# A score head in quadrants: one wide matmul split around four single blocks, and narrow tiles moved to the low rows

## The edit

In heads 9 to 31 the upper half of tile 4 becomes two matmuls of 256 keys, the first put ahead of the last four single blocks. In heads 0 to 8 three of the single blocks come first and two come between the narrow tiles, and the lower halves of tiles 2 and 1 are read from the LOW rows, where they were read from the HIGH ones; the upper half of tile 2 is cut at key 192, no longer at 256. `wide_scores` counts the added matmul for those who wait.

```diff
--- before.py
+++ after.py
@@ -369,6 +369,10 @@
         MADE = {4: 1, 3: 3, 1: 3, 2: 4, OWN: 5}
         SCORES = 5
 
+        def wide_scores(n):
+
+            return SCORES * (n + 1) + max(n - H, 0)
+
         def score_of(n, t):
             flat = psum.rearrange("p a n -> p (a n)")
             if t == 0:
@@ -549,7 +553,7 @@
             def load_qk(n):
                 if n >= QS:
 
-                    sp.wait_ge(scored_wide, SCORES * (n - QS + 1))
+                    sp.wait_ge(scored_wide, wide_scores(n - QS))
                     sp.wait_ge(scored_narrow, SCORES * (n - QS + 1))
                     sp.wait_ge(scored_own, n - QS + 1)
                 if n == 0:
@@ -1041,7 +1045,7 @@
                 if t == 0:
                     dve.wait_ge(scored_own, n + 1)
                 else:
-                    dve.wait_ge(scored_wide if t in WIDE else scored_narrow, SCORES * (n + 1))
+                    dve.wait_ge(scored_wide if t in WIDE else scored_narrow, wide_scores(n) if t in WIDE else SCORES * (n + 1))
                 if n >= 2 and AT[t] == 0:
                     dve.wait_ge(exped, NT * (n - 1))
                 dve.tensor_reduce(neg_max[r, s, AT[t]:AT[t] + 1], score_of(n, t), AX_X, ALU.max,
@@ -1355,20 +1359,22 @@
                     seen(n, 3, HIGH, 0).then_inc(scored_wide, 1)
                     seen(n, 3, HIGH, 1).then_inc(scored_wide, 1)
                     seen(n, 4, HIGH, 1, start=512, end=KEYS[4]).then_inc(scored_wide, 1)
-                    own_turned(n - 2, 0, NT)
+                    own_turned(n - 2, 0, 3)
                     if n >= 1:
                         pe.wait_ge(exped, NT * n)
-                    seen(n, 2, HIGH, 0).then_inc(scored_narrow, 1)
-                    seen(n, 2, LOW, 1, end=256).then_inc(scored_narrow, 1)
-                    seen(n, 1, HIGH, 0).then_inc(scored_narrow, 1)
-                    seen(n, 2, LOW, 1, start=256).then_inc(scored_narrow, 1)
+                    seen(n, 2, LOW, 1, end=192).then_inc(scored_narrow, 1)
+                    seen(n, 2, LOW, 0).then_inc(scored_narrow, 1)
+                    own_turned(n - 2, 3, NT)
+                    seen(n, 2, LOW, 1, start=192).then_inc(scored_narrow, 1)
+                    seen(n, 1, LOW, 0).then_inc(scored_narrow, 1)
                     seen(n, 1, LOW, 1).then_inc(scored_narrow, 1)
                     return
                 own_turned(n - 2, 0, 1)
                 seen(n, 2, HIGH, 1, end=288).then_inc(scored_narrow, 1)
                 seen(n, 2, LOW, 0).then_inc(scored_narrow, 1)
+                seen(n, 4, LOW, 1, end=256).then_inc(scored_wide, 1)
                 own_turned(n - 2, 1, NT)
-                seen(n, 4, LOW, 1).then_inc(scored_wide, 1)
+                seen(n, 4, LOW, 1, start=256).then_inc(scored_wide, 1)
                 seen(n, 4, LOW, 0).then_inc(scored_wide, 1)
                 seen(n, 3, HIGH, 0).then_inc(scored_wide, 1)
                 seen(n, 3, HIGH, 1).then_inc(scored_wide, 1)
```

## What the kernel has to compute

```python
scores = scale * np.matmul(q, k.transpose(0, 1, 3, 2))       # per head 576 x 576, inner width 64
mask = block_i >= block_j                                    # blocks of 64
attn = exp(where(mask, scores, -1e9) - max) / sum
x = attn @ v
h = relu(x @ w_in); u, v = halves(h)
x = (u * (w_spatial @ norm(v) + b)) @ w_out
out = x + relu(norm(x) * g @ w_ch1) @ w_ch2
```

## Baseline

| what | value |
|---|---|
| time, median of 3 runs | 770.31 us (770.19 to 771.09) |
| the profiled execution's own time | 770.7 us |
| its span | 768.9 us |
| PE busy | 758.6 us (99%), 5163 matmul records |
| DVE, ACT, POOL busy | 474.2, 365.4, 388.8 us |
| score matmuls (L1318) | 64.2 us busy, 704 records |
| granted tensor clock | full in all 40 slices |

### Its profile

The page is one execution under the profiler, slowest core; times in us unless marked ns, Lnnn a source line. Parts: engine busy times, 40 slices in busy tenths (PEclk is TensorE's granted clock), DMA queues, the critical chain, the costliest instruction groups (busy, mean ns, idle before and its releaser), DMA issues.

```text
span 768.9 us, 14302 instructions
## 1 busy us (share of the span) xinstructions
PE 758.6 (99%) x5163; PEld 666.5 (87%) x5163; DVE 474.2 (62%) x963; ACT 365.4 (48%) x970; POOL 388.8 (51%) x508
## 2 busy tenths in 40 slices
PE   8999999999999999999999999999999999999998
PEld 6777998779987898889888988989888898889886
DVE  6776655375544846267777666887566687444435
ACT  5886765365554656242543433444332354333331
POOL 4886855334542434223465554665545556554641
PEclk9999999999999999999999999999999999999999
DMA  7453421412224110141543211003100001300002
GB/s 240 153 182 124 149 78 48 133 53 68 68 75 132 65 48 2 42 137 55 170 141 101 69 55 56 29 1 123 55 28 2 1 0 63 103 1 1 0 1 83
DMA packets 38293, 56.40 MB, mean 73 GB/s; under 512 B 3152, under 2 KB 20560, under 8 KB 38224
## 3 DMA queue, kind: packets, MB, share of 16 engines
q1 hardware_dynamic: 38224, 55.49, 22.3%
HBM read 46.04 MB, written 9.44 MB: 72 GB/s over the span
## 4 chain that ended last, share of the span: by engine, by line
PE 94%; POOL 2%; DVE 1%; ACT 1%; issue 1%; DMA 1%; SPq 0%; POOLq 0%; ACTq 0%; DVEq 0%
PE psum L1428 25%; PE psum L1429 25%; PE psum L1427 25%; PE psum L1318 6%; PE psum L1389 4%; PE psum L1408 3%; PE psum L1413 2%; PE psum L1508 1%; POOL probs L703 1%; PE psum L1337 1%; ACT probs L817 1%; DMA qk_raw<-qk 1%; PE psum L1462 1%; PE psum L1460 1%; PE psum L1479 0%
## 5 line engine op out<-in xcount | busy, mean ns | idle before, releaser
L771 POOL TENSOR_TENSOR wp_r<-block,wp_r 128x256 fp32r<-128x256 f32 x168 | 133.8, 803 | 168.2 <-ACT wp_r L951 166.0
L1222 DVE TENSOR_TENSOR sums<-psum,sums 128x384 f32<-128x384 f32 x216 | 113.6, 554 | 105.9 <-PE psum L1429 105.1
L979 ACT ACTIVATE h_r<-sums 128x384 fp32r<-128x384 f32 x96 | 50.5, 526 | 228.9 <-PE psum L1429 119.1
L703 POOL TENSOR_SCALAR probs<-probs,row_inv 128x64 f32<-128x64 f32 (+4 forms) x160 | 87.5, 568 | 101.6 <-DVE row_inv L1058 101.6
L1429 PE MATMUL psum<-w_r,h_r 128*128 128x512 f32 x288 | 114.2, 397 | 0.0
L1428 PE MATMUL psum<-w_r,h_r 128*128 128x512 f32 x288 | 113.7, 395 | 0.0
L1427 PE MATMUL psum<-operand,wp_r 128*128 128x384 f32 x336 | 113.2, 337 | 0.2 <-DVE sums L1222 0.2
L1428 PE MATMUL psum<-operand,wp_r 128*128 128x384 f32 x336 | 113.0, 336 | 0.0
L1429 PE MATMUL psum<-operand,wp_r 128*128 128x384 f32 x336 | 112.4, 334 | 0.0
L1427 PE MATMUL psum<-w_r,h_r 128*128 128x512 f32 x288 | 111.9, 389 | 0.0
L1047 DVE TENSOR_REDUCE neg_max<-psum 64x1 f32<-64x64 f32 (+4 forms) x160 | 71.6, 486 | 49.7 <-PE psum L1318 48.9
(11 more groups left out here) (123 smaller groups left out, 1605.7 us busy)
## 6 DMA issues: line engine op xcount, KB each, us to landing
qk_raw<-qk SPq DMA_DIRECT2D x31, 576.0 KB, 4.5
block<-w_ch SPq DMA_DIRECT2D x32, 256.0 KB, 3.8
y_res<-y_scratch SPq DMA_DIRECT2D x18, 256.0 KB, 3.5
out<-y_res SPq DMA_DIRECT2D x18, 256.0 KB, 2.0
v_raw<-vN SPq DMA_DIRECT2D x16, 256.0 KB, 2.7
y_scratch<-mix_buf SPq DMA_DIRECT2D x16, 256.0 KB, 2.1
y_ring<-y_scratch SPq DMA_DIRECT2D x16, 256.0 KB, 2.7
w_raw<-w_in SPq DMA_DIRECT2D x8, 256.0 KB, 5.1
```

The costliest lines, as they stand in the source:

```text
L703: pool.tensor_scalar(probs[:, n % 2, c], probs[:, n % 2, c], row_inv[:, n % 2, AT[t]:AT[t] + 1], 1.0, ALU.mult, ALU.mult).then_inc(normed, 1)
L771: pool.tensor_tensor(wp_lo[:, n % WP], w1[i % BLOCKS][:, WEIGHT[j]], wp_hi[:, n % WP].bitcast(F32), ALU.subtract).then_inc(wp_lo_done, 1)
L1222: dve.tensor_tensor(dst, product_bank(i, j), other, ALU.add).then_inc(c_summed, 1)
```

## On the chip

New time over old: 0.9933, so faster.

The changed kernel takes 765.63 us (764.90 to 765.73, four runs); the kernel before, run beside it, 770.70 us (770.19 to 771.09). The ratio is 0.9933, 95% interval 0.9915 to 0.9950: 5.1 us less. The forecast was 768.5 us, range 766.0 to 771.5: the direction was right, the gain was nearly three times the 1.8 us that were forecast, and the time fell out of the range.

A forecast was written before the change was run, and what follows sets the result against it. The prediction took the matrix engine to bound the kernel, 758.6 us busy of 768.9. From 770.3 us it took 1.6 us for the late heads and 0.2 us for batch one: 768.5 us, range 766.0 to 771.5.

The forecast's parts named there:

- What bounds the kernel, and where: Whole kernel: matrix engine bound, 758.6 us busy of 768.9; late heads' gain, 1.6 us, all on the path, without idle time.
- The idle time: Late heads' score piece: low rows idle 0.12 us a head while four single blocks pass on the high rows.
- the sum: Late head's score piece: low rows 1.41 us, high rows 1.47 without waits, so some 0.38 of 1.85 us is lost.
- The price of one more matmul: Late heads: the added matmul with its weight load eats a third to half of 0.12 us, leaving 0.06 to 0.08.
- The rival by the number of passes: Late heads bound by 32 passes of 58 ns: added matmul costs 0.12 us a head, total 773.3 us; chance of slower 0.18.
- Batch one: Heads 2 to 8: blocks and narrow tiles at best 0.18 us shorter a head, counted as 0.2 us for all seven.
- The waits I took for batch one's: Batch one: the engine waits for others, 2.4 us of ten idle, so only 0.2 us gain was counted.

The follow-up runs named there:

- the first part of the change alone: Only batch one changed against the kernel before (blocks spread, narrow tiles' lower halves on the low rows), late heads as before: 770.68 us against 771.43, ratio 0.9991.

## Afterwards

### Why the prediction was wrong

**The main cause of the gain.** Each late head's score piece (heads 9 to 31; from its first score matmul to the first matmul of the attention output) takes 1.594 us where it took 1.852, in 22 heads 5.66 us together; the span fell by 5.1. With the late part of the change alone the ratio was 0.9933, that of the whole change. The 0.257 us are, but for 0.01, the time in which one quarter of the array, low rows and high outputs, had nothing to do: it had finished the head's first 64-column score 0.16 us after the head's start, and its next work, tile 4's upper half, started after 0.41 us, because four single blocks for another quarter stood ahead of it in the program. Now 256 of its columns stand ahead of the blocks and start after 0.16 us.

**What bounds the kernel, and where: right.** I said that the late heads' score pieces lie on the path and that the tensor engine has no idle time there. In 60 to 300 us it was busy 240.00 of 240 us before and after, and nearly all that a piece lost the kernel lost. One head fewer gains than I said, 22 and not 23: head 12 has no single blocks, and its piece stayed at 1.56 us.

**The idle time: the step that failed.** The prediction took the low rows as one stream at 0.45 ns a column and pass, and counted the 64 + 256 columns ahead of tile 4's upper half as 0.29 us of work, so that only 0.12 us of the 0.41 were idle. But the 256 columns belong to the other quarter of these rows; the quarter that matters had only the 64. And the 0.45 ns was read off matmuls of another data type: their operands are written as fp32r, and each leaves one record. A 256-column fp32 pass on a quarter takes 0.22 us (in the changed kernel the two passes of the first half start at 139.20 and 139.42 us), 0.86 ns a column. That is the rate of fp32 and not of the quarter: 128-column fp32 passes start 0.11 us apart on a quarter (140.33 and 140.43 us in the changed kernel) and on the whole array (12.12 and 12.23 us in the kernel before, the transposes). Two quarters of the same rows do not share it: with the lower halves of the narrow tiles put on the low rows, 1,984 columns against 1,216, batch one's piece was 2.14 to 2.23 us in five of six heads against 2.20, and the moved 256 columns ran while the other quarter of the same rows was at work. Counting four quarters at 0.86 ns gives about the same total as two halves at 0.45 (1.43 us for the fullest quarter, 832 columns, against 1.47), which is why the sum looked sound. But the idle quarter was idle for 0.25 us, not 0.12.

**The price of one more matmul: also wrong, to the same side.** The prediction let it, without a row for it, eat a third to half of the gain. With the cut made but left behind the blocks, the piece was 1.857 against 1.852 us: 0.005 us. Head 12, which has the cut but no blocks, says the same without any experiment, 1.557 to 1.562 us. Against it the blocks cost the other heads 0.295 us before the change and 0.032 after. Of the 0.257 us that were there, the prediction counted 0.06 to 0.08.

**The rival by the number of passes: didn't happen.** Had the piece been bound by 32 passes at 58 ns, two more would have cost 0.12 us a head; they cost 0.005.

**Batch one: small, as said, but for wrong reasons; that it came out near is luck.** I counted 0.2 us of gain there; with the first part of the change alone the ratio was 0.9991 (0.9982 to 0.9999), a gain of 0.1 to 1.4 us. The waits I took for batch one's, 2.4 us of ten in 50 to 60 us, are mostly not in it: head 9's piece starts at 51.61 us. In 40 to 50 us, within batch one, the engine was busy 9.81 of ten (kernel before; PE, PEld, DVE, ACT, POOL, clock, DMA):

```profile
40.00:50.00 10.00, 9.81 (x120) 8.18 (x119) 7.91 (x21) 9.08 (x31) 8.87 (x14) 1.00 0.49 173
```

And the score piece did not shorten by up to 0.18 us, it grew by 0.09. The scores themselves do end sooner, by about what was counted: the last pass starts 1.73 us in and not 1.95. But then the attention output waits for ScalarE's copy of the turned blocks, which starts 1.65 us after the head's start and no longer 1.50. The last block's last pass starts at 1.24 us in both kernels, but its completion is now seen only after that of a two-pass matmul of tile 2 which stands ahead of it and ends at 1.52. With the spreading alone, the lower halves left on the high rows, the piece was 2.57 us and the kernel took 772.3 against 770.8 us (one time each); with the halves moved alone, 2.14 to 2.23 us in five of six heads. Shortening the piece there by other orders (blocks ahead of the wide tiles; blocks together again) left the ratio of the whole between 0.9933 and 0.9940. That batch one's end is set by loads and GpSimd was not shown by a run of its own; shown is only that seven profiles with the same batch one ended it up to 2.0 us apart.

**What the prediction didn't see at all** is how narrow the gain's footing is. With the same matmul put ahead of the blocks uncut, the kernel took 773.1 us against 771.4 (one time, but the piece was 1.956 us in nearly every late head), slower than with nothing changed. The idle quarter was filled, but the blocks' completion was held back behind the 512-column matmul, whose last record ends 1.19 us after the head's start; their copy started at 1.32 and not 0.92 us, and the attention output waited for it. The cut at 256 fits because the first half's second pass, which starts at 0.38 us and lasts 0.38, ends at 0.76, before the last block does at 0.80. Cut at 384 the piece was 1.74 us, at 128 1.64, at 256 1.59. Where the attention output waited for the copy it started 0.64 us after it (1.32 to 1.96, 1.10 to 1.74); with the copy at 0.92 that would be 1.56 us, so the 1.594 us of the changed kernel leave some 0.03 us to spare, by this estimate.

### What to carry to other kernels

When small matmuls share the array, keep a ledger for each part of the array, with the time at which the program order first lets it have work, and not for rows or for the engine as a whole: what is worth moving is the work of a part that sits idle behind another part's instructions. Take the ns per column from a matmul of the same data type. Before moving a matmul ahead of another, look who waits for that other one: its completion may be seen only after that of all matmuls ahead of it, so what is put in front should end no later than it.

### What the runs showed of the hardware

**The quarters stream by themselves.** A 64-column pass of the blocks comes every 0.06 us (139.33, 139.39), a 256-column pass lasts 0.22 us, whether or not another quarter of the same rows is at work: the second pass of tile 2's lower half gave way to the next after 0.22 us both in the kernel before (140.84 to 141.06), with the other quarter of its rows idle until 140.97, and in the changed one (139.33 to 139.54), with that quarter at work throughout. This was seen for fp32 operands with 64 rows and 64 outputs. The Trainium skill, "TensorEngine Tiling (Array Packing)", section "Key Properties", says that tiles operate independently and can load weights and multiply in parallel; the traces agree on the multiplying, with 1.59 us for 3,200 columns of two passes, which one after the other at 0.86 ns would be 5.5 us.

**But work reaches them in program order, a few passes ahead.** In the kernel before, these block passes start after the first pass of tile 4's upper half (140.97 us, 0.41 us after the head's start), though they stand ahead of it:

```profile
141.02 0.22 PE L1337 MATMUL psum<-ident,probs 64*64 64x64 f32 x1
...
141.08 0.22 PE L1337 MATMUL psum<-ident,probs 64*64 64x64 f32 x1
...
141.14 0.22 PE L1337 MATMUL psum<-ident,probs 64*64 64x64 f32 x1
```

Three passes were still to start in their quarter when the free quarter got its work; the passes before them had held it up, as far as the order of starts tells. The kernel with the blocks ahead of the wide tiles shows three again: tile 4's lower half started in its free quarter at 35.73 us, 0.42 us after the head's start, with the last three block passes still to come. No other place was read for it.

**Completions are signalled in program order.** The blocks' consumer started 0.92, 0.92, 1.11, 1.32 and 1.32 us after the head's start with 128, 256, 384, 512 and 256 + 256 columns put ahead of them, while the last block pass started at 0.58 us in the changed kernel, with the whole matmul ahead and with the cuts at 128 and 384. The Trainium skill, "TensorE: Matmul & The Clock Gate", section "The mechanism", says that matmuls start and end in program order. For the ends the runs agree, as far as a signal shows them. For the starts they don't: in the kernel before, both passes of the last block (141.08 and 141.14 us, above) start after the first pass of tile 4's upper half (140.97), which stands behind that block in the program.
